# Reworking the first twelve microseconds of a fused attention and feed-forward kernel: head 0 loaded and rounded by halves of its tokens, head 1 loaded into other memory, one score moved behind other work

## The chip, the core and the metric

The kernel runs on one core of a Trainium2 chip. The metric is the device time of one execution in microseconds (us), the median of several runs. The core has a matrix engine (TensorE, PE in the profile; its weight loads are PEld), a vector engine (VectorE, DVE), a scalar engine (ScalarE, ACT), GpSimd (POOL), and SyncE (SP), which here only issues DMA transfers. Every engine works through its own program in order, and semaphores tie the programs together.

## The reference

Sixteen heads (2 batches of 8) of masked attention over 768 tokens of 64 values, then two feed-forward networks. The part that matters here is the attention:

```python
q_bits = (np.einsum('bhsd,dk->bhsk', q, proj) > 0)      # proj: 64 x 6
k_bits = (np.einsum('bhsd,dk->bhsk', k, proj) > 0)
mask = q_bucket[:, :, :, None] == k_bucket[:, :, None, :]   # all 6 bits agree
scores = scale * np.matmul(q, k.transpose(0, 1, 3, 2))
scores = np.where(mask, scores, -1000000000.0)
attn = np.exp(scores - max); attn = attn / (sum(attn) + 1e-09)
out = np.matmul(attn, v)
```

Behind it come `h = x @ w_in; (h - tanh(h)) @ w_out` on 1536 x 512, and four experts of `relu(x @ w1) @ w2`, weighted by normalized probabilities.

## The kernel before

Matrix products run in a rounded 32-bit format (fp32r). To keep accuracy each operand is split into its rounded value (`..._hi`) and the remainder (`..._lo`). Of a head, queries and keys lie transposed, 64 rows by 768 tokens, and are loaded twice, onto rows 0 to 63 and rows 64 to 127, by `load_halves`.

Per head the steps are these. `q_round` and `k_round` (on ACT for heads 0 and 1, on POOL after that) write `q_hi` and `k_st`. `q_rest` and `k_rest` write the remainders `q_lo` (rows 0 to 63) and `k_st` (rows 64 to 127). `bits` on PE multiplies these by four constant matrices made from `proj` (`projq_h0`, `projq_hl`, `projk_ll`, `projk_hh`); it gives the bits of queries and keys for 384 tokens at a time in two banks of the accumulation memory. `take_bits` on DVE turns them into a large number or zero, and SP carries them by DMA (`spread_bits`, with `spread_keys`) to rows 64 to 127 of `q_lo` and `k_hi`. There the product of the scores adds the mask for nothing. For head 0 alone DVE writes the bits straight to those places, without a DMA (lines 1123 and 1126).

A head has six tiles of 128 queries. For each tile PE computes `score` (line 1415, four matmuls), DVE runs `clamp` (line 1027), which copies and takes the extreme of each row, ACT takes the exponential (line 735), PE transposes the result in `turn` (line 1426, six transposes, 1.5 blocks of 512 columns), ACT rounds each block (line 742), and DVE's `rest_turned` (line 1034) computes the block's remainder. `weigh` (line 1445) then multiplies the blocks by the values, in parts of six matmuls in head 0's time. The score runs two tiles ahead of `turn`. There are two places for scores; the bits of the next head take one of them once per head, which is why the order around tile 1 or 2 is special (`slot_of`, `side_slot`).

The order on each engine is written out by hand in `pair`. `first` is true in head 0 alone, `qt` is the tile. In head 0 PE runs after each `turn` of tile 1 the bits of head 1, and the scores of head 1 (from the call at `qt == 4`) wait for `spread_ready`, the landing of head 1's three spread DMAs.

Ahead of head 0 stands a prologue. SP issues the two loads of `proj`, the two of head 0's queries, then waits for `q_lo_ready` before head 1's queries go into the same `q_raw`. ACT issues the two loads of head 0's keys. DVE clears memory, waits for `proj`, builds the four matrices (lines 999 to 1020), takes both remainders of head 0 whole (lines 1115 and 1119), and after PE's `bits` writes the bits of head 0. PE meanwhile runs 7 matmuls on zeros (line 1481). POOL fills constants and then prepares head 1: `q_scale`, `q_rest`, `k_rest`.

Of the kernel before, what the change touches and what calls it, by code (L numbers as in the profile page):

```python
# [42 lines left out]
def lsh_attention_two_ffn(nc, qT, kT, vP, proj, w_in, w_out, probs, w1, w2, out):  # L43
# [23 lines left out]
    with ExitStack() as whole:  # L67
# [79 lines left out]
        p_loaded = sem("p_loaded")  # L147
        const_ready = sem("const_ready")
# [58 lines left out]
        def load_halves(engine, to, rows, loaded):  # L207
            for lanes in (slice(0, D), slice(D, P)):
                engine.dma_start(to[lanes, :], rows).then_inc(loaded, 16)

# [110 lines left out]
        with nc.Block() as block:  # L321
            @block.sync
            def _(sp):
                def load_q(h):
                    wait(sp, q_lo_ready, h)
                    load_halves(sp, q_raw, head_of(qT, h), q_loaded)

                def load_k(h):
                    wait(sp, k_lo_ready, h)
                    if isinstance(h, int) and h == 1:  # L330
                        sp.wait_ge(k_hi0_ready, 1)
                    load_halves(sp, k_raw, head_of(kT, h), k_loaded)
# [113 lines left out]
            def _(pool):  # L446

                pool.memset(proj_f32[:], 0.0).then_inc(const_ready, 1)
# [9 lines left out]
                def q_scale(h):  # L458

                    pool.wait_ge(q_loaded, 32 * h + 32)  # L460
# [3 lines left out]
                    pool.tensor_scalar(q_raw[:], q_raw[:], QSCALE, 1.0, ALU.mult,  # L464
                                       ALU.mult).then_inc(q_scaled, 1)
# [8 lines left out]
                def q_rest(h, b):  # L474
                    pool.wait_ge(q_scaled, h)
                    pool.wait_ge(q_hi_ready, h + 1)
                    pool.wait_ge(k_hi_ready, h + 1)
                    pool.tensor_tensor(q_lo[b][0:D, :], q_raw[0:D, :], q_hi[b][0:D, :].bitcast(F32),
                                       ALU.subtract).then_inc(q_lo_ready, 1)

                def k_round(h, b):
                    pool.wait_ge(k_loaded, 32 * h + 32)
# [5 lines left out]
                def k_rest(h, b):  # L488
                    pool.wait_ge(k_hi_ready, h + 1)
                    pool.wait_ge(q_lo_ready, h + 1)  # L490
                    pool.tensor_tensor(k_st[b][D:P, :], k_raw[D:P, :], k_st[b][D:P, :].bitcast(F32),
# [144 lines left out]

                q_scale(1)
# [84 lines left out]
            def _(act):  # L722
                def q_round(h, b):

                    act.wait_ge(q_loaded, 32 * h + 32)
                    act.activation(q_hi[b][:], q_raw[:], ACT.Copy, scale=QSCALE).then_inc(q_hi_ready, 1)

                def k_round(h, b):
                    act.wait_ge(k_loaded, 32 * h + 32)
                    wait(act, score_full, QT * (h - 1))  # L730
                    act.activation(k_st[b][:], k_raw[:], ACT.Copy).then_inc(k_hi_ready, 1)
# [260 lines left out]
            def _(dve):  # L992

                dve.memset(x_f32[:, 0:HALF], 0.0).then_inc(zeros_ready, 1)
                dve.memset(q_lo[0][D:P, :].bitcast(F32), 0.0)
                dve.wait_ge(p_loaded, 32)
                dve.wait_ge(const_ready, 1)
                for block in range(0, P, BLOCK):
# [3 lines left out]

                    dve.memset(bit_from[block:block + BLOCK, :],
                               TINY if (block < D) == (block % D > 0) else 0.0)
                dve.wait_ge(proj_ready, P // BLOCK)
                ks, qs = slice(0, D), slice(D, P)
                dve.memset(projk_hh[:, qs].bitcast(F32), 0.0)
                dve.memset(projk_ll[:, qs].bitcast(F32), 0.0)
                dve.memset(projq_hl[:, ks].bitcast(F32), 0.0)
                dve.memset(projq_h0[0:D, ks].bitcast(F32), 0.0)  # L1010
                dve.memset(projq_h0[D:P, qs].bitcast(F32), 0.0)
# [18 lines left out]
                def rest_turned(h, qt):  # L1030
                    for m in turned_by(qt):
# [82 lines left out]
                dve.wait_ge(q_hi_ready, 1)  # L1114
                dve.scalar_tensor_tensor(out=q_lo[0][0:D, :], in0=q_raw[0:D, :], scalar=QSCALE,
                                         in1=q_hi[0][0:D, :].bitcast(F32), op0=ALU.mult,
                                         op1=ALU.subtract).then_inc(q_lo_ready, 1)
                dve.wait_ge(k_hi_ready, 1)
                dve.tensor_tensor(k_st[0][D:P, :], k_raw[D:P, :], k_st[0][D:P, :].bitcast(F32),
                                  ALU.subtract).then_inc(k_lo_ready, 1)  # L1120

                dve.wait_ge(bits_full, 1)
                dve.tensor_scalar(q_lo[0][D:P, :].rearrange("p (n c) -> p n c", n=2),
                                  slots[1][D:P, :, 0:HALF], bit_from[D:P, :], BIT,
                                  ALU.is_ge, ALU.mult)
                dve.tensor_scalar(k_hi[0][D:P, :].rearrange("p (n c) -> p n c", n=2),
                                  slots[1][0:D, :, 0:HALF], bit_from[0:D, :], BIT,
                                  ALU.is_ge, ALU.mult).then_inc(bits_taken, 1)
# [246 lines left out]
            def _(pe):  # L1375
                def bits(h, b, side, ended=None):

                    pe.wait_ge(q_lo_ready, h + 1)
# [266 lines left out]
```

## Time and profile before

| | |
|---|---|
| median of 3 runs | 1006.72 us (1006.39 to 1007.02) |
| the profiled execution: its own time | 1006.95 us |
| its span in the profile | 1005.2 us |
| PE matmul busy | 987.0 us, 98% of the span |
| DVE, ACT, POOL busy | 672.9, 462.6, 443.9 us |
| mean granted TensorE clock | 0.998 of full speed |

The span runs from the first recorded event to the last; 1.75 us of the execution's time lie outside it. Busy time of an engine does not count its waits. The chain of waits is followed back from the last instruction, and names for every stretch of time what everything later stood on.

### The profile page before, as it was taken

Reading aid. Unit: us, or ns where it says so; the run is one execution under the profiler, and the core shown is the slowest. Engines: PE = TensorE matmul, PEld = TensorE weight load, DVE = VectorE, ACT = ScalarE, POOL = GpSimd, SP = SyncE. Lnnn points to the kernel's source line nnn. Section 1 sums busy time; section 2 is a strip of 40 time slices with the busy share of each in tenths; the row PEclk is TensorE's granted clock in tenths of the full one; section 3 lists DMA queues with packets and bytes.
Section 4 is the critical chain, followed back from the end, with each engine's and each line's share of the span. In section 5 each row is a group of like instructions: output and inputs, shape, how many; then the busy total and the mean of one; then the engine's idle time right before and its main releaser. Section 6 shows DMA issues by size and latency. Waiting matters only on the chain.

```text
span 1005.2 us, 16461 instructions
## 1 busy us (share of the span) xinstructions
PE 987.0 (98%) x5408; PEld 911.3 (91%) x5408; DVE 672.9 (67%) x1119; ACT 462.6 (46%) x849; POOL 443.9 (44%) x436
## 2 busy tenths in 40 slices
PE   7999999999999999999999999999999999999998
PEld 5989999998899999999888989989889898898987
DVE  6888888887855555555896555665555655556555
ACT  4887888888444344344543323223232232322321
POOL 3677779998565373554633404123041230412100
PEclk9999999999999999999999999999999999999999
DMA  5566566662101002010020100101002010020002
GB/s 137 154 168 169 164 178 168 177 160 80 37 22 43 22 21 63 21 42 21 22 63 22 43 22 21 63 21 42 21 21 63 21 42 21 21 63 21 21 20 105
DMA packets 50724, 65.40 MB, mean 65 GB/s; under 512 B 5408, under 2 KB 32128, under 8 KB 50688
## 3 DMA queue, kind: packets, MB, share of 16 engines
q1 hardware_dynamic: 50528, 64.58, 22.9%
q10 hardware_dynamic: 160, 0.39, 0.1%
q8 instruction: 15, 0.25, 0.1%
q14 instruction: 21, 0.17, 0.1%
HBM read 44.07 MB, written 3.19 MB: 47 GB/s over the span
## 4 chain that ended last, share of the span: by engine, by line
PE 89%; DVE 5%; issue 2%; ACT 2%; DMA 1%; POOL 1%; SPq 1%; DVEq 0%; ACTq 0%
PE ps L1498 32%; PE ps L1521 25%; PE ps L1529 11%; PE ps L1415 6%; PE ps L1445 6%; PE ps L1426 6%; PE ps L1389 2%; DVE xq_lo L1078 1%; DVE xq_raw L1066 1%; DVE hb L1193 0%; DMA q_lo<-k_st 0%; DMA proj_raw<-in_proj 0%; DVE acc L1207 0%; ACT wd_hi L783 0%; DVE acc L1220 0%
## 5 line engine op out<-in xcount | busy, mean ns | idle before, releaser
L1498 PE MATMUL ps<-xq_hi,wu_lo 128*128 128x384 f32 x672 | 227.0, 338 | 2.3 <-DVE xq_lo L1078 1.1
L1498 PE MATMUL ps<-xq_hi,wu_hi 128*128 128x384 f32 x672 | 226.2, 337 | 0.0
L1498 PE MATMUL ps<-xq_lo,wu_hi 128*128 128x384 f32 x672 | 226.1, 336 | 0.0
L1224 DVE SCALAR_TENSOR_TENSOR acc<-ps,p_norm,acc 128x512 f32<-128x512 f32 x180 | 135.0, 750 | 100.9 <-PE ps L1521 95.3
L589 POOL TENSOR_TENSOR wu_lo<-wu_raw,wu_hi 128x768 fp32r<-128x768 f32 (+1 forms) x48 | 103.9, 2186 | 219.0 <-ACT wu_hi L779 219.0
L1521 PE MATMUL ps<-wd_lo,g_hi 128*128 128x512 f32 x384 | 150.9, 393 | 0.0
L1521 PE MATMUL ps<-wd_hi,g_hi 128*128 128x512 f32 x384 | 150.9, 393 | 0.0
L1521 PE MATMUL ps<-wd_hi,g_lo 128*128 128x512 f32 x384 | 150.6, 392 | 0.0
L1498 PEld LDWEIGHTS ps<-xq_hi,wu_lo 128*128 128x128 f32 x672 | 126.1, 188 | 8.4 <-ACT hb L845 1.7
L1498 PEld LDWEIGHTS ps<-xq_lo,wu_hi 128*128 128x128 f32 x672 | 126.2, 188 | 3.9
L924 ACT ACTIVATE g_hi<-hb 128x384 fp32r<-128x384 f32 x96 | 50.5, 526 | 165.5 <-DVE hb L1182 100.7
L1498 PEld LDWEIGHTS ps<-xq_hi,wu_hi 128*128 128x128 f32 x672 | 126.1, 188 | 0.0
L656 POOL TENSOR_TENSOR g_lo<-hb,g_hi 128x384 fp32r<-128x384 f32 x64 | 71.7, 1122 | 109.1 <-ACT g_hi L855 109.1
L1034 DVE TENSOR_TENSOR pT_lo<-ps,pT_hi 128x512 fp32r<-128x512 f32 x144 | 94.7, 685 | 18.9 <-ACT pT_hi L742 18.5
L735 ACT ACTIVATE prob<-prob,neg_max 128x768 f32<-128x768 f32 x96 | 90.3, 941 | 25.9 <-DVE prob L1027 24.8
L1027 DVE TENSOR_SCALAR_CACHE_REDUCE prob<-ps 128x768 f32<-128x768 f32 x96 | 90.7, 945 | 4.2 <-PE ps L1415 4.2
L1529 PE MATMUL ps<-g_hi,wd_lo 128*128 128x384 f32 x256 | 86.4, 337 | 3.2 <-DVE acc L1207 1.6
L1521 PEld LDWEIGHTS ps<-wd_hi,g_hi 128*128 128x128 f32 x384 | 72.1, 188 | 16.7
L1529 PE MATMUL ps<-g_hi,wd_hi 128*128 128x384 f32 x256 | 86.1, 336 | 0.0
L1529 PE MATMUL ps<-g_lo,wd_hi 128*128 128x384 f32 x256 | 85.9, 336 | 0.0
L742 ACT ACTIVATE pT_hi<-ps 128x512 fp32r<-128x512 f32 x144 | 80.4, 594 | 11.2 <-PE ps L1426 10.3
L1521 PEld LDWEIGHTS ps<-wd_hi,g_lo 128*128 128x128 f32 x384 | 72.1, 188 | 12.5
(123 smaller groups left out, 1757.1 us busy)
## 6 DMA issues: line engine op xcount, KB each, us to landing
wu_raw<-in_w SPq DMA_DIRECT2D x64, 128.0 KB, 3.0
wd_raw<-in_w SPq DMA_DIRECT2D x16, 512.0 KB, 3.5
q_raw<-in_qT SPq DMA_DIRECT2D x32, 192.0 KB, 3.3
k_raw<-in_kT SPq DMA_DIRECT2D x30, 192.0 KB, 3.3
wu_raw<-in_w_in SPq DMA_DIRECT2D x32, 128.0 KB, 2.3
wd_raw<-in_w_out SPq DMA_DIRECT2D x8, 512.0 KB, 3.7
v_raw<-in_vP SPq DMA_DIRECT2D x16, 192.0 KB, 2.8
inv_rows<-inv_dram SPq DMA_DIRECT2D x16, 192.0 KB, 3.4
```

The costliest lines, as they stand in the source:

```text
L589: rest = pool.tensor_tensor(wu[par][1][:, slots, :, :], wu_raw[:, slots, :, :], wu[par][0][:, slots, :, :].bitcast(F32), ALU.subtract)
L656: pool.tensor_tensor(g_lo[par][:, f, l * HALF:(l + 1) * HALF], hb[:, h, :], g_hi[par][:, f, l * HALF:(l + 1) * HALF].bitcast(F32), ALU.sub ...
L735: act.activation(prob[t % 3][:], prob[t % 3][:], ACT.Exp, bias=neg_max[:, t:t + 1], scale=-1.0, accum_out=total[:, t:t + 1]).then_inc(exp_ ...
L742: act.activation(pT_hi_flat[:, m * BANK:(m + 1) * BANK], turn_ps[m % 3], ACT.Copy).then_inc(pT_hi_ready, 1)
L1027: dve.tensor_scalar(prob[t % 3][:], score_ps[slot][:, 0:S], MASKED, None, ALU.min, ALU.min, accum_out=neg_max[:, t:t + 1]).then_inc(clampe ...
L1034: dve.tensor_tensor(pT_lo_flat[:, cols], turn_ps[m % 3], pT_hi_flat[:, cols].bitcast(F32), ALU.subtract).then_inc(pT_lo_ready, 1)
L1224: dve.scalar_tensor_tensor(out=part_of, in0=source, scalar=scale, in1=part_of, op0=ALU.mult, op1=ALU.add).then_inc(down_taken, 1)
L1415: mm = pe.matmul(score_ps[slot_of(b, qt, first)][:, k0:k1], x[:, rows], y[:, k0:k1], start=m == 0, stop=m == 1)
L1426: mm = pe.transpose(turn_ps[m % 3][:, at * P:(at + 1) * P], prob[t % 3][:, k * P:(k + 1) * P], ident[:])
L1498: mm = pe.matmul(to, w[:, wslot, k, :], x[:, xslot, k, :], start=start and k + m == 0, stop=k == 1 and m == 2, skip_group_check=not start)
L1521: mm = pe.matmul(to, x[:, f, rows], y[:, f, :], start=f + m == 0, stop=f == FC - 1 and m == 2)
L1529: mm = pe.matmul(to, x[:, f, rows], y[:, f, cols], start=f + m == 0, stop=f == FC - 1 and m == 2)
```

## The change

It touches only what runs ahead of head 0 and in head 0.

- Head 0's loads are cut by tokens (`load_first`): half 0 (tokens 0 to 383), half 1. The queries go onto rows 0 to 63 alone. SP issues both halves of the queries and one of the keys' four pieces, ACT the other three. The two loads of `proj` move from SP's queue to POOL's, ahead of POOL's constants.
- Head 1's raw queries and keys go into the first 2 x 768 columns of `acc`, an output accumulator not in use yet, so that SP need not wait for `q_raw` to be free. The calls `q_raw_of` and `k_raw_of` pick the place.
- ACT rounds head 0 by halves (`first_round`): queries onto rows 0 to 63, keys, then the queries again onto rows 64 to 127 from rows 0 to 63.
- The remainders of head 0 are taken by halves, the queries' by DVE, the keys' by POOL (before both whole on DVE).
- DVE's clears of `bit_from` and of the four matrices stand ahead of the wait for `proj`.
- PE's `bits` of head 0 waits per half and signals per half; DVE writes the bits by halves, keys before queries. The first score waits for both halves of the keys' bits and the first half of the queries'; tile 1 waits for the second half as well.
- In head 0 DVE takes head 1's bits after the remainder of block 1 and before that of block 2 (before ahead of both).
- In head 0 PE computes the score asked for at tile 4, head 1's first, after `weigh` and `turn` of tile 4 (before ahead of both).
- 6 matmuls on zeros in place of 7.

```diff
+        def load_first(engine, to, rows, loaded, n, lane=0):
+            lanes = slice(lane * D, lane * D + D)
+            engine.dma_start(to[lanes, tokens(n)], rows[:, tokens(n)]).then_inc(loaded[n], 16)
...
-                load_halves(sp, proj_raw, proj, p_loaded)
-                load_q(0)
-                load_q(1)
+                for n in range(2):
+                    load_first(sp, q_raw, qT[0], q0_loaded, n)
+                load_first(sp, k_raw, kT[0], k0_loaded, 1)
+                load_halves(sp, q_raw_of(1), head_of(qT, 1), q_loaded)
+                load_halves(sp, k_raw_of(1), head_of(kT, 1), k_loaded)
                 load_v(0)
-                load_k(1)
                 spread_beside(1, 1)
                 load_q(2)
...
             def _(pool):
+                load_halves(pool, proj_raw, proj, p_loaded)
                 pool.memset(proj_f32[:], 0.0).then_inc(const_ready, 1)
...
+                for n in range(2):
+                    if n == 0:
+                        pool.wait_ge(const_ready, 3)
+                        pool.wait_ge(k0_hi_first, 1)
+                    else:
+                        pool.wait_ge(k_hi_ready, 1)
+                    pool.tensor_tensor(k_st[0][D:P, tokens(n)], k_raw[D:P, tokens(n)],
+                                       k_st[0][D:P, tokens(n)].bitcast(F32),
+                                       ALU.subtract).then_inc(k0_lo_ready if n == 0 else k_lo_ready, 1)
+                pool.wait_ge(k_lo_ready, 1)
                 q_scale(1)
...
+                def first_round(n):
+                    act.wait_ge(q0_loaded[n], 16)
+                    act.activation(q_hi[0][0:D, tokens(n)], q_raw[0:D, tokens(n)], ACT.Copy,
+                                   scale=QSCALE).then_inc(q0_hi_first if n == 0 else q_hi_ready, 1)
+                    act.wait_ge(k0_loaded[n], 32)
+                    act.activation(k_st[0][:, tokens(n)], k_raw[:, tokens(n)],
+                                   ACT.Copy).then_inc(k0_hi_first if n == 0 else k_hi_ready, 1)
+                    act.activation(q_hi[0][D:P, tokens(n)], q_raw[0:D, tokens(n)], ACT.Copy,
+                                   scale=QSCALE).then_inc(q0_hi_beside, 1)
...
-                load_halves(act, k_raw, head_of(kT, 0), k_loaded)
-                q_round(0, 0)
-                k_round(0, 0)
+                for lane in range(2):
+                    load_first(act, k_raw, kT[0], k0_loaded, 0, lane)
+                load_first(act, k_raw, kT[0], k0_loaded, 1, 1)
+                for n in range(2):
+                    first_round(n)
...
+                        if first and qt == 2:
+                            rest_turned(h, 1, only=1)
                         if qt == 1 + first:
                             if more:
                                 take_bits(h + 1, side_slot(b, first))
...
-                        if not (first and qt == 0):
+                        if first and qt == 2:
+                            rest_turned(h, 1, only=2)
+                        elif not (first and qt == 0):
                             rest_turned(h - (qt == 0), (qt - 1) % QT)
...
+                for n in range(2):
+                    dve.wait_ge(q0_hi_first if n == 0 else q_hi_ready, 1)
+                    dve.scalar_tensor_tensor(out=q_lo[0][0:D, tokens(n)], in0=q_raw[0:D, tokens(n)], scalar=QSCALE,
+                                             in1=q_hi[0][0:D, tokens(n)].bitcast(F32), op0=ALU.mult,
+                                             op1=ALU.subtract).then_inc(q0_lo_first if n == 0 else q_lo_ready, 1)
...
+                dve.wait_ge(bits0_first, 1)
+                first_bits(0, k_hi, ks, k0_bits_first)
+                first_bits(0, q_lo, qs, q0_bits_first)
                 dve.wait_ge(bits_full, 1)
+                first_bits(1, k_hi, ks, bits_taken)
+                first_bits(1, q_lo, qs, q0_bits_last)
...
+                        if at_zero(h):
+                            pe.wait_ge(q0_hi_beside, n + 1)
+                            pe.wait_ge(q_lo_ready if n else q0_lo_first, 1)
+                            pe.wait_ge(k_lo_ready if n else k0_lo_ready, 1)
...
-                        if qt != 1 + first:
+                        if qt != 1 + first and not (first and qt == 4):
                             next_score()
...
-                        if qt == 1 + first:
+                        if qt == 1 + first or (first and qt == 4):
                             next_score()
```

The order on DVE from the last matrix step to the start of head 0 and through the bits of head 1. `q_lo`, `k_st` are the remainders of head 0, `q_lo<-ps` and `k_hi<-ps` its bits, `bits_kq` the bits of head 1, `pT_lo` the remainders of turned blocks. Before:

```order
L1020 TENSOR_TENSOR projq_hl<-proj_f,projq_hl 64x64
L1115 SCALAR_TENSOR_TENSOR q_lo<-q_raw,q_hi 64x768
L1119 TENSOR_TENSOR k_st<-k_raw,k_st 64x768
L1123 TENSOR_SCALAR q_lo<-ps,bit_from 64x768
L1126 TENSOR_SCALAR k_hi<-ps,bit_from 64x768
L1027 TENSOR_SCALAR prob,neg_max<-ps 128x768 x3
L1034 TENSOR_TENSOR pT_lo<-ps,pT_hi 128x512
L1027 TENSOR_SCALAR prob,neg_max<-ps 128x768
L1042 TENSOR_SCALAR bits_kq<-ps,bit_from 128x768
L1034 TENSOR_TENSOR pT_lo<-ps,pT_hi 128x512 x2
```

In the change, the same place:

```order
L1070 TENSOR_TENSOR projq_hl<-proj_f,projq_hl 64x64
L1170 SCALAR_TENSOR_TENSOR q_lo<-q_raw,q_hi 64x384 x2
L1175 TENSOR_SCALAR k_hi<-ps,bit_from 64x384
L1175 TENSOR_SCALAR q_lo<-ps,bit_from 64x384
L1175 TENSOR_SCALAR k_hi<-ps,bit_from 64x384
L1175 TENSOR_SCALAR q_lo<-ps,bit_from 64x384
L1077 TENSOR_SCALAR prob,neg_max<-ps 128x768 x3
L1084 TENSOR_TENSOR pT_lo<-ps,pT_hi 128x512
L1077 TENSOR_SCALAR prob,neg_max<-ps 128x768
L1084 TENSOR_TENSOR pT_lo<-ps,pT_hi 128x512
L1092 TENSOR_SCALAR bits_kq<-ps,bit_from 128x768
L1084 TENSOR_TENSOR pT_lo<-ps,pT_hi 128x512
```

The keys' remainder has left DVE, the rest of head 0's steps are in halves, and `bits_kq` stands one `pT_lo` later.

The order on PE in head 0, from `turn` of tile 3 (the six transposes that write from `prob`) to `turn` of tile 4. The products of `k_hi`, `q_lo` and `k_st`, `q_hi` are a score, those of `pT_lo`, `pT_hi` with `v_st` are `weigh`. Before:

```order
L1426 MATMUL ps<-ident,prob 128x128 x6
L1415 MATMUL ps<-k_hi,q_lo 128x512
L1415 MATMUL ps<-k_hi,q_lo 128x256
L1415 MATMUL ps<-k_st,q_hi 128x512
L1415 MATMUL ps<-k_st,q_hi 128x256
L1445 MATMUL ps<-pT_lo,v_st 128x384
L1445 MATMUL ps<-pT_hi,v_st 128x384
L1445 MATMUL ps<-pT_lo,v_st 128x384
L1445 MATMUL ps<-pT_hi,v_st 128x384
L1445 MATMUL ps<-pT_lo,v_st 128x384
L1445 MATMUL ps<-pT_hi,v_st 128x384
L1426 MATMUL ps<-ident,prob 128x128 x6
```

In the change:

```order
L1493 MATMUL ps<-ident,prob 128x128 x6
L1512 MATMUL ps<-pT_lo,v_st 128x384
L1512 MATMUL ps<-pT_hi,v_st 128x384
L1512 MATMUL ps<-pT_lo,v_st 128x384
L1512 MATMUL ps<-pT_hi,v_st 128x384
L1512 MATMUL ps<-pT_lo,v_st 128x384
L1512 MATMUL ps<-pT_hi,v_st 128x384
L1493 MATMUL ps<-ident,prob 128x128 x6
L1482 MATMUL ps<-k_hi,q_lo 128x512
L1482 MATMUL ps<-k_hi,q_lo 128x256
L1482 MATMUL ps<-k_st,q_hi 128x512
L1482 MATMUL ps<-k_st,q_hi 128x256
```

The score, head 1's first, has moved behind one part of `weigh` and one `turn`.

## Rows read from the trace of the kernel before

**Rows 1.** The page, busy time and share of each engine
```profile
PE 987.0 (98%) x5408; PEld 911.3 (91%) x5408; DVE 672.9 (67%) x1119; ACT 462.6 (46%) x849; POOL 443.9 (44%) x436
```
**Rows 2.** PE's waits, whole span: releaser, total us, times, longest
```profile
PE ps L1415 <- DVE k_hi L1126: 2.1, 1, 2.1
PE ps L1389 <- DVE k_st L1119: 2.0, 1, 2.0
...
PE ps L1426 <- DVE pT_lo L1034: 1.6, 2, 1.3
...
PE ps L1415 <- issue: 0.8, 1, 0.8
```
**Rows 3.** The chain, first 14 us: start us, us, what
```profile
1.40 3.51 DMA proj_raw<-in_proj
...
4.93 0.17 DVE proj_f L999 x2
...
6.46 0.19 DVE projq_h L1012
...
7.51 0.95 DVE q_lo L1115
...
8.49 0.97 DVE k_st L1119
...
9.60 1.65 PE ps L1389 x8
...
11.27 1.02 DVE q_lo L1123
...
12.30 1.02 DVE k_hi L1126
...
13.37 0.98 PE ps L1415 x4
```
**Rows 4.** The chain, 15 to 29 us
```profile
15.48 1.62 PE ps L1415 x4
17.10 1.16 PE ps L1426 x6
...
19.62 1.31 PE ps L1389 x6
...
20.96 1.02 DVE bits_kq L1042
...
22.63 0.44 PE ps L1426 x2
...
25.14 0.79 issue
25.93 0.94 PE ps L1415 x4
26.86 1.05 PE ps L1445 x6
27.92 0.66 PE ps L1426 x6
28.57 0.70 PE ps L1415 x4
```
**Rows 5.** Windows: stretch, us, busy (x) of five engines, granted clock, DMA
```profile
14.50:15.00 0.50, 0.50 (x4) 0.27 (x2) 0.50 (x1) 0.46 (x1) 0.00 (x0) 0.59 0.00 0
...
17.50:18.00 0.50, 0.50 (x5) 0.50 (x4) 0.50 (x1) 0.01 (x1) 0.47 (x1) 0.50 0.02 0
```
**Rows 6.** Timeline of SP: the last spread DMA of head 1
```profile
22.53 0.60 SPq L352 DMA_DIRECT2D k_hi<-bits_kq  x1
```
**Rows 7.** Groups by form: op, shapes, count, busy us, mean ns
```profile
L1193 DVE TENSOR_TENSOR hb<-hb,tanh_h 128x384 f32<-128x384 f32 x48 | 35.4, 738 | 3.3 <-ACT tanh_h L827 1.9
...
L1193 DVE TENSOR_TENSOR hb<-ps,tanh_h 128x384 f32<-128x384 f32 x16 | 8.9, 555 | 8.0 <-ACT tanh_h L827 7.9
```
**Rows 8.** Groups by form on POOL and ACT
```profile
L504 POOL TENSOR_TENSOR v_st<-v_raw,v_st 128x384 fp32r<-128x384 f32 x16 | 16.2, 1014 | 1.3
```

More of the change, by code:

```diff
@@ L147, in lsh_attention_two_ffn @@
         p_loaded = sem("p_loaded")
+        q0_loaded = [sem(f"q0_loaded{n}") for n in range(2)]
+        k0_loaded = [sem(f"k0_loaded{n}") for n in range(2)]
+        q0_hi_first, k0_hi_first = sem("q0_hi_first"), sem("k0_hi_first")
+        k0_lo_ready = sem("k0_lo_ready")
+        q0_lo_first = sem("q0_lo_first")
+        q0_hi_beside = sem("q0_hi_beside")
+        bits0_first, k0_bits_first = sem("bits0_first"), sem("k0_bits_first")
+        q0_bits_first, q0_bits_last = sem("q0_bits_first"), sem("q0_bits_last")
         const_ready = sem("const_ready")
@@ L324, in load_q @@
                 def load_q(h):
-                    wait(sp, q_lo_ready, h)
+                    wait(sp, q_lo_ready, 1 if isinstance(h, int) and h == 2 else h)
+                    if isinstance(h, int) and h == 2:
+                        sp.wait_ge(q0_hi_beside, 2)
                     load_halves(sp, q_raw, head_of(qT, h), q_loaded)
                 def load_k(h):
-                    wait(sp, k_lo_ready, h)
-                    if isinstance(h, int) and h == 1:
+                    wait(sp, k_lo_ready, 1 if isinstance(h, int) and h == 2 else h)
+                    if isinstance(h, int) and h == 2:
                         sp.wait_ge(k_hi0_ready, 1)
@@ L474, in q_rest @@
                 def q_rest(h, b):
+                    if isinstance(h, int) and h == 1:
+                        pool.wait_ge(q_lo_ready, h)
                     pool.wait_ge(q_scaled, h)
@@ L995, in _ @@
                 dve.memset(q_lo[0][D:P, :].bitcast(F32), 0.0)
+                ks, qs = slice(0, D), slice(D, P)
+                for block in range(0, P, BLOCK):
+                    dve.memset(bit_from[block:block + BLOCK, :],
+                               TINY if (block < D) == (block % D > 0) else 0.0)
+                dve.memset(projk_hh[:, qs].bitcast(F32), 0.0)
+                dve.memset(projk_ll[:, qs].bitcast(F32), 0.0)
+                dve.memset(projq_hl[:, ks].bitcast(F32), 0.0)
+                dve.memset(projq_h0[0:D, ks].bitcast(F32), 0.0)
+                dve.memset(projq_h0[D:P, qs].bitcast(F32), 0.0)
                 dve.wait_ge(p_loaded, 32)
@@ L1028, in clamp, with rest_turned @@
                                       ALU.min, accum_out=neg_max[:, t:t + 1]).then_inc(clamped, 1)
-                def rest_turned(h, qt):
-                    for m in turned_by(qt):
+                def rest_turned(h, qt, only=None):
+                    for m in turned_by(qt) if only is None else (only,):
                         cols = slice(m * BANK, (m + 1) * BANK)
@@ L1111, in pair, with first_bits @@
                             invert(h - 1, 1 - b)
[L1114 to L1120, printed above, removed]
-                dve.wait_ge(bits_full, 1)
[L1123 to L1128, printed above, removed]
+                for n in range(2):
[3 more added lines that the diff above has]
+                                             op1=ALU.subtract).then_inc(q0_lo_first if n == 0 else q_lo_ready, 1)
+                def first_bits(n, to, own, done):
+                    dve.tensor_scalar(to[0][D:P, tokens(n)], slots[1][own, n, 0:HALF], bit_from[own, :], BIT,
+                                      ALU.is_ge, ALU.mult).then_inc(done, 1)
+                dve.wait_ge(bits0_first, 1)
+                first_bits(0, k_hi, ks, k0_bits_first)
+                first_bits(0, q_lo, qs, q0_bits_first)
+                dve.wait_ge(bits_full, 1)
+                first_bits(1, k_hi, ks, bits_taken)
+                first_bits(1, q_lo, qs, q0_bits_last)
                 clamp(0, 0, 0)
@@ L1403, in score @@
                             pe.wait_ge(k_hi0_ready, 1)
+                            pe.wait_ge(k0_bits_first, 1)
+                            pe.wait_ge(q0_bits_first, 1)
+                    if at_zero(h) and qt == 1:
+                        pe.wait_ge(q0_bits_last, 1)
                     if qt == SIDE + first:
```

46 lines of the change are left out of this document (24 added, 22 removed).

## The prediction

> **What bounds the kernel now.** I began with the page: PE is busy for 98% of the span [rows 1]. A kernel in that state is shortened only by PE work taken out or by PE idle time taken out. The change takes out one matmul on zeros, which only fills a wait, so everything hangs on idle time. PE's waits came next. Three of the longest lie in the first 26 us: 2.0 us for the remainders of head 0 (line 1119), 2.1 us for its bits (line 1126), and 1.3 of the 1.6 us for a block's remainder (line 1034). A wait of 0.8 us that ends with "issue" stands there too [rows 2]. Then I followed the chain through this stretch. Up to 13.37 us it is a serial prologue: the load of `proj` lands at 4.91, the matrices take until 7.48, two remainders on DVE until 9.46, eight matmuls from 9.60 to 11.25, two writes of bits on DVE until 13.32, first score at 13.37 [rows 3]. From 15.48 to 29 us the chain is nearly all PE, with two holes: DVE's `bits_kq` from 20.96 with the remainder behind it, until PE goes on at 22.63, and the 0.79 us ahead of the score at 25.93 [rows 4]. Nothing in that chain calls the last one's releaser by name. The spread DMA issued at 22.53 [rows 6] does: its semaphore is what that score waits for in the code, and 25.93 is 3.40 us behind its issue. From 25.93 on the chain is PE back to back, so what matters is how early PE gets there and how much of its work is by then done.
>
> The windows add one thing. The granted TensorE clock is 1.00 until 14.5 us, averages 0.59 in the next half microsecond, and is still 0.50 in the one up to 18.0, that is 1.2 in place of 2.4 GHz [rows 5]. Ahead of the fall PE sat idle from 11.25 to 13.37 us. Under it one score takes 1.62 us and one `turn` 1.16, against 0.70 and 0.66 later [rows 4].
>
> **The change part by part.** Sums are against the profiled execution, 1006.95 us with a span of 1005.20 and 1.75 outside it; that is 0.23 above the median of the runs, 1006.72.
>
> *Matrices.* Four clears of `bit_from` and five of the matrices leave the stretch behind `proj`. Before it took from 4.93 to 7.48, 2.55 us. What stays: four small scalings, of which two took 0.17 us of the chain, so 0.4 with 0.1 for the wait behind them, and the copies and differences from 6.46 to 7.48, 1.02 us [rows 3]. Sum 1.5, gain 1.0. The clears now run while DVE waits for `proj` anyway; if `proj` came 1 us earlier that cover would begin to go.
>
> *Remainders.* PE waited for two on DVE, 0.95 and 0.97 us, 1.98 in the chain with its gaps [rows 3]. It now waits for half of one. A 384-column operation on DVE takes 0.555 [rows 7], so PE starts at 4.93 + 1.5 + 0.55 + 0.15 = 7.15 or so, not at 9.60. Gain here 1.4. POOL does the keys' halves at 1.01 us each [rows 8]; the first needs ACT's rounding of the first half of keys.
>
> *ACT and the loads.* `proj` took 3.51 us from 1.40 to 4.91 [rows 3]. By the same latency, with issues 0.6 apart [rows 6], the first queries land at about 4.2, the first keys at 4.8, the last keys at 5.4. Six ACT halves at 0.5, an estimate a little under DVE's 0.555 [rows 7], run from 4.2 to 7.3. The first keys are rounded near 5.3 and the last near 6.8, so POOL's remainders run from 5.3 to 6.3 and from 6.8 to 7.8; both are in time for PE's 7.15 and 7.85. So these cost nothing, hidden behind DVE's matrices; with that cover gone, each would cost its own lateness, at most the 1.0 of one POOL half.
>
> *Bits on PE.* DVE can begin after four matmuls, not eight: half of 1.65 us less the drain that stays, gain 0.7. *Bits on DVE.* Two writes took 1.03 each. The first score now waits for three halves. A half costs 0.51 by proportion and 0.62 if 0.2 of an operation is fixed; I take 0.6, three are 1.8, gain 0.2. The fourth half runs under the first score, and the first clamp needs that score anyway.
>
> These give 3.3 us: first score at 10.1 in place of 13.37.
>
> *What may take it back.* (a) `proj` on POOL's queue: no DMA of POOL's is in this trace. Bounds: it lands as on SP, at 4.9, or, if each of the two issues holds the queue for twice SP's 0.6, about 1.2 later. I take 0.1, since the two loads are tiny and the queue is empty; POOL's own constants move behind the issues, and only `proj_f`'s clear is waited for, long before 4.9. (b) DVE and POOL now both run two-input operations on the same memory. In the trace such a DVE operation with both inputs there averages 738 ns, the same one with one input from the accumulation memory 555 [rows 7], so something on the order of 0.2 us an operation, more when it meets a POOL operation head on. POOL's two halves run from 5.3 to 6.3 and 6.8 to 7.8, DVE's differences and both query halves from 5.9 to 7.6. Bounds: nothing, or DVE stands still for both, 1.9 us. I take 0.5.
>
> The Trainium skill (SBUF — State Buffer, Who interferes with whom) says that a VectorE instruction with two SBUF inputs and a GpSimd instruction that reads SBUF exclude each other, the later one blocking until the first is done. This case's trace agrees in kind (738 against 555 ns). By the rule at its worst for this order, DVE loses the 1.9 us above, and the first score stands near 12.
>
> First score then at 10.7, gain 2.7.
>
> *The clock.* PE's gap between bits and score shrinks from 2.12 us (11.25 to 13.37) to about 1.7, and the matmuls on zeros end just ahead of the bits. If the clock stays at 2.4 GHz, PE saves 1.62 - 0.70 and 1.16 - 0.66, 1.4 us. But `bits_kq` on DVE then has one block's remainder more ahead of it (22.63 less 21.98, 0.65 us), and DVE's clamps and ACT's exponentials become what is late next. Bounds 0 and 1.4; I take 0.7.
>
> *Remainder ahead of bits_kq.* It removes PE's wait until 22.63, but the score that follows is held by the spread DMAs, 3.95 us behind the end of `bits_kq`. Alone it gains nothing. What it does is let PE be done sooner with the work that lies ahead of that score.
>
> *Score behind weigh and turn.* This turns the wait for the spread DMAs into work: when the score starts, 1.05 + 0.66 = 1.71 us of matmuls [rows 4] are already done. Does it fit? From the end of head 1's bits PE has `turn`, two scores, `turn`, `weigh`, `turn`: 3 x 0.66 + 2 x 0.70 + 1.05 = 4.4 us, and the landing comes 1.02 + 3.95, 5.0 us behind it. It fits if DVE's remainders come in time; two of them stand behind clamps, and I leave 0.1 for that. Gain 1.6; bounds 0.6 and 1.7.
>
> *Head 1's loads.* SP issues them behind head 0's, with no wait. Landing near 7 to 8 us, rounded by ACT until 9.5, POOL's three steps (its two remainders are twice the 1.01) done by 14. PE wants them at about 15.8. Hidden, with about 2 us to spare.
>
> Sum: 2.7 + 0.7 + 1.6 = 5.0. 1006.95 - 5.0 = 1001.95 for a profiled execution, and for the median 1006.72 - 5.0 = **1001.7 us**. The rest of the kernel is PE back to back or moves as a whole.
>
> **The rivals.**
>
> 1. *All mechanisms work, size as above* (first score 10 to 11.3, reorder at least 1.2): 1000.8 to 1002.8. Chance 0.62.
> 2. *DVE and POOL block each other fully*, as in the skill's rule above. For it: the 738 ns. Against it: POOL may come second and wait, and its second half is not needed before DVE's first two writes of bits. Gain 1.4 + 0.7 + 1.6 = 3.7: 1003.0. Chance 0.15.
> 3. *The clock stays high and DVE's prologue is not disturbed*: 3.3 + 1.4 + 1.7 = 6.4, 1000.3. Chance 0.09.
> 4. *The gain in the prologue is absorbed*: head 1's data or the spread DMAs are late by as much (all first loads now crowd the queues), or the clock falls in a worse place. Then only part of the reorder stays, gain under 2: 1004.8 to 1006.7. Against it: head 1's steps have 2 us to spare. Chance 0.09.
> 5. *Slower.* One mechanism: `proj` on POOL's queue. Nothing of head 0 on DVE or PE can start without it. Each microsecond behind 4.9 is lost one for one, and the total gain of 5.1 without delay is gone when it lands at 10 us; 2.5 us worse than that gives 1009.2. The longest latency that the rows show is 3.51 us, and this needs over 9. Chance 0.05.
>
> The Trainium skill (DMA: Bandwidth & Descriptors, Latency and other measured facts) gives about 1 us to the first byte for a DMA issued from GpSimd and 0.6 for the others. No run here shows it yet; by it `proj` would be 0.4 us later than I have it, an estimate.
>
> **How the numbers follow.** The forecast is the first case, 1001.7. The range leaves out the slower case, the worst half of the fourth and the best of the third, and takes in full blocking with a `proj` 1 us late: 1000.2 to 1004.2. Two microseconds, 0.2%, is about what a measurement of this kernel can tell from no change. Faster by more holds cases 1 to 3 and a small part of 4: 0.88. Within it: most of 4, 0.08. Slower by more: 0.04, nearly all of case 5.
>
> **What the profile after would show.** First score (line 1482) at 10.7 us, 10 to 12; head 0's first `bits` matmul near 7.2; `proj` landing near 5. The granted clock at 1.00 from 14.5 to 18. DVE's two query halves about 0.55 us each, or over 1 us where POOL runs. Head 1's first score directly behind a `turn` with at most 0.3 us idle, where 0.79 stood. PE idle in the first 26 us down by some 4 us. The prediction is wrong if `proj` lands after 6, if DVE waits for POOL for over 1.5 us, or if PE waits anew in head 0 for a remainder ahead of `weigh`.

## The result and the profile after

The changed kernel takes 1002.36 us (median of 6 runs, 1002.05 to 1002.95), the kernel before, timed beside it, 1006.54 (6 runs). The ratio is 0.9958, 95% interval [0.9947, 0.9968]: 4.2 us faster. The forecast was 1001.7, in a range of 1000.2 to 1004.2. The profiled execution took 1002.28 us, with a span of 1000.5, against 1006.95 and 1005.2. Of these 4.7 us, 0.5 are a wait of PE's for a spread DMA between 30 and 100 us that this one profile of before has and the other has not; the medians' 4.2 are the number to explain.

The chain after, from the load of `proj` to head 1's first score, to be read beside [rows 3, 4] (start us, us, what):

```profile
2.04 2.99 DMA proj_raw<-in_proj
...
5.06 0.40 DVE proj_f L1058 x4
...
5.67 0.94 DVE projk_hh L1063
...
7.20 0.94 DVE projq_hl L1070
...
8.18 0.56 DVE q_lo L1170
...
8.99 0.95 PE ps L1449 x4
...
11.26 0.62 DVE k_hi L1175
...
11.92 0.98 PE ps L1482 x4
...
18.56 0.93 DVE bits_kq L1092
...
20.96 0.61 DVE pT_lo L1084
21.57 0.14 issue
21.70 1.31 PE ps L1512 x6
23.01 0.71 PE ps L1493 x6
23.72 1.41 PE ps L1482 x8
```

The first score stands at 11.92 us, not at 13.37. That is 1.45 us where I had 2.7. Two steps on DVE are long, 0.94 in the chain at lines 1063 and 1070. Further down, from 16.4 to 21.6, the chain now runs over DVE, with no spread DMA in it. `weigh` starts at 21.70 and head 1's first score follows `turn` at 23.5 without a gap. Before, that score started at 25.93 with 1.71 us more of PE's work, the `weigh` and `turn` that now lie ahead of it, still to do.

PE's waits in the first 26 us after, to be read beside [rows 2] (releaser, total us, times, longest):

```profile
PE ps L1449 <- DVE q_lo L1170: 1.7, 1, 1.7
...
PE ps L1482 <- DVE k_hi L1175: 1.3, 1, 1.3
...
PE ps L1512 <- DVE pT_lo L1084: 0.5, 1, 0.5
```

The waits of 2.0 and 2.1 us are 1.7 and 1.3, the 1.3 for a remainder and the 0.8 with "issue" are gone, and a new 0.5 ahead of `weigh` has come. In all PE is idle for 5.43 of the first 26 us, 7.75 before. The two windows of [rows 5] read 1.00 in the granted clock now:

```profile
14.50:15.00 0.50, 0.48 (x4) 0.16 (x2) 0.27 (x2) 0.50 (x3) 0.42 (x2) 1.00 0.90 264
...
17.50:18.00 0.50, 0.50 (x5) 0.50 (x4) 0.50 (x3) 0.50 (x2) 0.00 (x0) 1.00 0.00 0
```

The timelines of DVE and POOL between 5 and 9 us show what the long steps are (start us, us, engine, line, op, tiles, shapes, count). DVE:

```profile
5.48 0.19 DVE L1062 CAST projq_h<-proj_f 64x64 fp32r<-64x64 f32 x1
...
5.59 1.02 DVE L1063 CAST projk_hh<-proj_f 128x64 fp32r<-128x64 f32 x1
...
7.12 1.02 DVE L1070 TENSOR_TENSOR projq_hl<-proj_f,projq_hl 64x64 fp32r<-64x64 f32 x1
```

POOL:

```profile
5.56 1.00 POOL L670 TENSOR_TENSOR k_st<-k_raw,k_st 64x384 fp32r<-64x384 f32 x1 [1.88 <-ACT k_st L766]
...
6.99 1.07 POOL L670 TENSOR_TENSOR k_st<-k_raw,k_st 64x384 fp32r<-64x384 f32 x1 [0.43 <-ACT k_st L766]
```

A cast of 64 columns that takes 0.18 us elsewhere took 1.02, and it ended at 6.61, 0.05 behind the end of POOL's first remainder at 6.56. The difference that takes 0.22 us elsewhere took 1.02 and ended at 8.14, 0.08 behind the end of POOL's second at 8.06. It looks as if each waited out a POOL operation; e1 and e7 below test that. Together they lost 1.02 - 0.18 + 1.02 - 0.22 = 1.64 us.

### The profile page after: what moved, and what is told of

Same layout as the page of the kernel before. It is cut to its first block, busy times and chain, and to the rows that moved or that the text cites. A ratio compares the mean times of both kernels' runs of the same rounds, so it can differ in the third digit from the quotient of the medians.

```text
span 1000.5 us, 16473 instructions
## 1 busy us (share of the span) xinstructions
PE 985.2 (98%) x5406; PEld 909.7 (91%) x5406; DVE 672.9 (67%) x1121; ACT 462.7 (46%) x853; POOL 446.9 (45%) x440
## 4 chain that ended last, share of the span: by engine, by line
PE 89%; DVE 5%; issue 2%; ACT 2%; POOL 1%; DMA 0%; DVEq 0%; ACTq 0%; POOLq 0%
PE ps L1565 32%; PE ps L1588 26%; PE ps L1596 11%; PE ps L1512 7%; PE ps L1482 6%; PE ps L1493 6%; PE ps L1449 2%; DVE xq_lo L1128 1%; DVE xq_raw L1116 1%; DVE hb L1248 0%; DVE acc L1262 0%; DVE pT_lo L1084 0%; ACT prob L783 0%; ACT wd_hi L831 0%; DMA proj_raw<-in_proj 0%
```

## The experiments

All times are medians of 5 to 11 runs. The kernel before was timed beside them: 1006.81 beside e1 to e4, 1006.65 beside e5 to e8, 1006.52 beside e9 to e12. The ratios are against these; they are taken from all the executions and can differ a little from the ratio of the medians. Each execution lists its mean granted clock. A fall as in [rows 5] brings that mean to 0.998; 0.999 or 1.000 means that the clock did not fall so long anywhere.

### Both key remainders on DVE (e1)

```diff
                 for n in range(2):
                     ...  # the queries' half n
+                    dve.wait_ge(k0_hi_first if n == 0 else k_hi_ready, 1)
+                    dve.tensor_tensor(k_st[0][D:P, tokens(n)], k_raw[D:P, tokens(n)],
+                                      k_st[0][D:P, tokens(n)].bitcast(F32),
+                                      ALU.subtract).then_inc(k0_lo_ready if n == 0 else k_lo_ready, 1)
```

POOL's two remainders are taken out.

> The change with both halves of head 0's key remainders on DVE instead of POOL. Theory (DVE and POOL exclude each other): the two operations that took 1.02 us in the changed kernel, the cast of projk_hh and the last difference of projq_hl, are back at 0.18 and 0.22, the matrices are done at about 6.6 us, four halves of remainders follow at 0.55, the first score starts at about 10.8 in place of 11.92, and the time is about 1.1 us below the changed kernel's 1002.4: 1001.2. Rival (the crowded DMA or something else in the memory slows DVE): the long operations stay long, DVE has two operations more, first score at 12.9 or later, 1003.3.

1001.87 us, ratio 0.9948 [0.9934, 0.9961]. DVE's timeline:

```profile
5.70 0.18 DVE L1055 CAST projk_hh<-proj_f 128x64 fp32r<-128x64 f32 x1
...
6.40 0.22 DVE L1062 TENSOR_TENSOR projq_hl<-proj_f,projq_hl 64x64 fp32r<-64x64 f32 x1
```

Both steps are short again and the first score stands at 10.96, 0.96 earlier, although DVE has two operations more. The loads are issued as in the change and at the same times, so they are not what made the two long. The time is 0.5 below the changed kernel's first timing (0.8 if each is taken against the kernel before beside it), less than the 1.1 expected, in the direction of the theory. The profiled executions differ by 0.87.

### POOL's first remainder held until the matrices are done (e7)

```diff
                         pool.wait_ge(const_ready, 3)
+                        pool.wait_ge(proj_ready, P // BLOCK + 2)
                         pool.wait_ge(k0_hi_first, 1)
```

> The change with POOL's first remainder held until DVE has finished the matrices. Nothing else differs. Exclusion theory: the cast and the last difference are short again, matrices done at 6.6; the blocking now falls on a query half or on POOL, first score at 11.2 to 11.6, time 0.3 to 0.7 below the changed kernel: 1001.9. Rival (something other than POOL slows DVE): the two stay at 1.02 us and POOL's delay is added, 1003.0 or more.

1001.58 us, ratio 0.9949 [0.9935, 0.9962]. A wait was added and the kernel got faster, by 0.5 to 0.9 us, by which of the change's two timings (this one and e10) and against which kernel before one counts. The matrices are done at 6.56, the first score stands at 11.10. The blocking did not go, it moved to pairs whose order costs less. DVE, then POOL:

```profile
6.59 1.82 DVE L1171 SCALAR_TENSOR_TENSOR q_lo<-q_raw,q_hi 64x384 fp32r<-64x384 f32 x2
```

```profile
6.71 2.58 POOL L671 TENSOR_TENSOR k_st<-k_raw,k_st 64x384 fp32r<-64x384 f32 x2 [3.02 <-DVE projq_hl L1071]
```

Two halves that take 0.55 and 1.0 us each alone took 1.82 and 2.58 for the pair: each engine waited for the other in turn. POOL's two took 1.3 us each, DVE's 0.55 and 1.35.

### The loads of proj back on SP (e8)

```diff
-                load_halves(pool, proj_raw, proj, p_loaded)
...
+                load_halves(sp, proj_raw, proj, p_loaded)
                 for n in range(2):
                     load_first(sp, q_raw, qT[0], q0_loaded, n)
```

> The change with the two loads of proj back at the head of SP's queue. They land at 4.9 in place of 5.04; head 0's queries land 1.3 us later, near 5.4, ACT's roundings and POOL's remainders move back by as much. If POOL's queue costs little, the two differ by less than 0.5 us, either way: 1002.0 to 1002.9. If ACT's order makes the queries' lateness count in full: 1003.5.

1000.99 us, ratio 0.9944 [0.993, 0.9957]: better than e1 and e7, against my expectation. Two things come together ahead of the remainders. On POOL's queue the first issue started at 1.30 us and `proj` was usable at 5.06; on SP's it starts at 0.75 and DVE starts at 4.55. And with the queries 1.1 us later (ACT's first rounding starts at 5.03, not 3.93), POOL's first remainder starts at 6.11, behind the end of the matrices at 6.00, so that nothing in them is blocked. The blocking falls on the remainders instead (POOL's pair takes 2.60 us, DVE's second half 0.77). This does not show why the median is lower: in this profile the first score stands at 11.25, no sooner than in e7, because the matmuls on zeros ran until about 8.5 us and the first bits stood behind them.

### Both repairs at once (e9), and the changed kernel again (e10)

e9 has the edits of e8 and of e1.

> The change with both repairs: the loads of proj at the head of SP's queue and both halves of the key remainders on DVE. If POOL's blocking and the late matrices were the two losses, nothing of DVE's is over 0.6 us ahead of the first clamp, the first score starts at 10.2 to 10.8 and the time is 1000.5. If proj on SP has already taken all there is (DVE waits for the queries that come later), it is within 0.3 of 1001.0.

1000.98 us, ratio 0.9945 [0.9932, 0.9959], the same as e8. Its profiled execution has the first score at 10.30, but no median gain over e8 shows. The two are as good as any version found: 1.1 us below the change in its timing beside e9, 1.4 below its first.

> The changed kernel as it is, beside the others on this chip: 1002.4, the cast of projk_hh and the last difference of projq_hl again at about 1.02 us.

1002.12 us, ratio 0.9954 [0.9941, 0.9968]. In this execution `proj` came 0.4 us later, the first score stands at 12.35, and the blocked operations are others:

```profile
5.93 1.03 DVE L1062 CAST projq_h<-proj_f 64x64 fp32r<-64x64 f32 x1
...
7.43 0.98 DVE L1068 TENSOR_TENSOR projq_h<-proj_f,projk_hh 64x64 fp32r<-64x64 f32 x1
```

The profiles of e2, e3 and e6, which leave this stretch as the change has it, show the same pair, at 0.94 to 1.00 us each. It is whichever DVE operation meets POOL's, not those two as such; my expectation named the wrong ones.

### The score back ahead of weigh and turn (e2)

```diff
-                        if qt != 1 + first and not (first and qt == 4):
+                        if qt != 1 + first:
```

The other condition goes back likewise.

> The change with head 1's first score again ahead of weigh and turn of tile 4. Theory: the score waits for the spread DMAs (3.4 us behind the last issue, so until 23.4) with 1.7 us less work done; the time rises by 1.6, to 1004.0. Rival (DVE's remainders hold the work that was moved ahead anyway, as the 0.75 us wait ahead of weigh in the changed kernel shows): the rise is 0.8 to 1.0, 1003.3.

1003.55 us, ratio 0.9969 [0.9957, 0.9981]: 1.2 above the change, between the two forecasts. The chain shows why, and where the moved score had hidden the DMA:

```profile
19.50 0.48 SPq L373
...
20.03 3.02 DMA k_hi<-bits_kq
...
23.15 0.94 PE ps L1482 x4
```

PE waits 2.0 us for this DMA and starts the score at 23.15, some 0.3 sooner than in the change but with 1.71 us less done. One of the six executions has a mean clock of 0.998, and a span of 1003.0 us where the other five have 1001.5 to 1001.9.

### Head 1's bits ahead of both remainders again (e3)

```diff
-                        if first and qt == 2:
-                            rest_turned(h, 1, only=1)
...
-                        if first and qt == 2:
-                            rest_turned(h, 1, only=2)
-                        elif not (first and qt == 0):
+                        if not (first and qt == 0):
```

> The change with head 1's bits taken ahead of both remainders again. Theory A (DVE's chain of clamps and remainders bounds head 0, the spread DMAs don't): bits_kq starts some 0.4 us sooner and PE waits for the remainder of block 1 as before, but PE has slack there; within 0.3 us of the changed kernel, 1002.1 to 1002.7. Theory B (PE's earlier turn counts): the time rises by up to 1.2, the wait before, to 1003.6.

1003.51 us, ratio 0.9963 [0.9949, 0.9977], 1.15 above the change: theory B. The chain:

```profile
18.32 1.02 DVE bits_kq L1092
19.34 0.61 DVE pT_lo L1084
...
19.99 0.44 PE ps L1489 x2
20.43 0.71 PE ps L1478 x4
...
22.88 1.28 PE ps L1508 x6
```

PE's wait of 1.3 us for the remainder is back. It delays the score behind it to 20.43 (18.81 in the change), hence its clamp and its remainders on DVE, hence `weigh`, which starts at 22.88, not 21.70: 1.18 us, the whole rise.

### Only the two reorderings, on the kernel before (e5)

The two edits above, applied to the kernel before, with its prologue left as it was.

> The kernel before with the two reorderings of head 0 alone (score behind weigh and turn, one remainder ahead of head 1's bits), the prologue as it was. Theory: their gain doesn't need the prologue; 1.6 less, 1004.9, with a granted clock that still falls at 14.5. Rival (the slow clock stretches PE's work so that it no longer fits ahead of the spread DMAs): 1.0 or less, 1005.5.

1005.06 us, ratio 0.9982 [0.9973, 0.9991]: 1.6 faster, as the theory had it. The clock fell in six of the eleven executions and made no clear difference (medians 1005.07 with the fall, 1004.84 without).

### PE's gap filled, on the kernel before (e4)

```diff
                 bits(0, 0, slots[1])
+                for _ in range(3):
+                    pe.matmul(o_ps[:, 0:HALF], x_f32[:, 0:P], x_f32[:, 0:HALF], start=True, stop=True)
```

> The kernel before with three matmuls on zeros between head 0's bits and the first score, which fill some 1.9 of PE's 2.1 us of idle time there. Nothing of their product is used. If the fall of the clock costs what I booked, the granted clock stays at 1.00 from 14.5 to 18 us and the time falls by 0.7: 1005.8. If PE's time there counts in full, by 1.4: 1005.1. If DVE's and ACT's chain hides it, or the clock falls all the same, no change: 1006.5.

1006.57 us, ratio 0.9996 [0.9987, 1.0005]: no change. The fill did what it was to do:

```profile
14.50:15.00 0.50, 0.50 (x5) 0.35 (x3) 0.45 (x1) 0.27 (x1) 0.00 (x0) 1.00 0.00 0
```

The clock stays at 2.4 GHz, but the time saved is handed back in a wait of 0.9 us ahead of head 1's bits. The chain shows what holds them: head 1's keys, loaded into memory that was free only then. ACT rounds them ahead of head 0's exponentials and must wait for them, so its exponentials and then DVE's clamps come late. POOL's remainder of the same keys ended at 19.55, 0.25 ahead of the bits, and would have held them next.

```profile
11.00 3.71 DMA k_raw<-in_kT
...
14.73 0.85 ACT k_st L731
...
19.80 1.31 PE ps L1389 x6
```

### Head 1 loaded early, on the kernel before (e11), and with the gap filled (e12)

```diff
-                load_q(1)
+                load_halves(sp, q_raw_of(1), head_of(qT, 1), q1_loaded)
+                load_halves(sp, k_raw_of(1), head_of(kT, 1), k1_loaded)
                 load_v(0)
-                load_k(1)
```

The two helpers are those of the change; head 1 counts on semaphores of its own.

> The kernel before with head 1's raw queries and keys loaded early into acc, nothing else. Head 1's remainders on POOL then end some 5 us sooner. Theory (two covers lie over each other, the slow clock on PE and head 1's remainders on POOL): taking this one alone leaves PE slow until 18 us, the bits of head 1 still start near 19.5, no change to 0.3 us, 1006.4. Rival (head 1's lateness alone bounds this stretch): 0.7 to 1.1 less, 1005.7.

1004.85 us, ratio 0.9986 [0.9977, 0.9996]: 1.7 faster by the medians, 1.4 by the ratio. My theory of two covers said no change; the rival said 0.7 to 1.1. The profiled execution, 1005.76 us, is one in which the clock fell:

```profile
13.60 4.03 PE ps L1430 x12
...
19.64 1.07 PE ps L1404 x6
...
25.41 0.94 PE ps L1430 x4
```

Twelve matmuls of three scores take 4.03 us, and head 1's bits start at 19.64, where they stood before (19.62), although POOL's remainders for them were ready at 14.81. That part is the theory of two covers as written.

> The kernel before with head 1 loaded early into acc and the three matmuls on zeros between head 0's bits and the first score, whose product is not used. Each alone: nothing or little. Theory (two covers): together the bits of head 1 start at about 18.5 in place of 19.6 and the time falls by 1.1, to 1005.5. Rival (the clock is worth nothing here): as with the early load alone.

1005.12 us, ratio 0.9987 [0.9978, 0.9996]. By the medians the fill adds nothing to the early load. In the profiled execution the clock did not fall:

```profile
18.87 1.07 PE ps L1404 x6
...
24.62 0.94 PE ps L1430 x4
```

Over e4's profile, which is filled too, the early load starts head 1's bits at 18.87, not 19.80, and its first score at 24.62, not 26.05: 1.4 us. Over e11's profile, where the clock fell, both come 0.8 us sooner. The medians hide this, because the clock did not fall in every execution of e11, nor stay up in every one of e12. Sorted by the mean clock of each execution:

| | 0.999 or more | 0.998 or less |
|---|---|---|
| before, beside these | 1006.62 (10 executions) | 1006.48 (11) |
| e11 | 1004.65 (6; 1004.59 to 1004.85) | 1005.88 (5; 1005.39 to 1006.54) |
| e12 | 1004.94 (8; 1004.65 to 1005.71) | 1006.20 (3) |

In the kernel before the fall costs nothing, by its own executions too. With head 1 loaded early it goes with 1.2 us. The early load brings 0.6 us where the clock falls and 2.0 where it stays. So neither forecast holds: the two covers lie over each other for the most part, and the rival's 0.7 to 1.1 is the price for neither group. This sorting was done on the finished runs and is not an edit of its own, and where in an execution without a profile the clock fell isn't known.

### The change without the early load of head 1 (e6)

```diff
-                load_halves(sp, q_raw_of(1), head_of(qT, 1), q_loaded)
-                load_halves(sp, k_raw_of(1), head_of(kT, 1), k_loaded)
+                sp.wait_ge(q_lo_ready, 1)
+                sp.wait_ge(q0_hi_beside, 2)
                 load_halves(sp, q_raw, head_of(qT, 1), q_loaded)
                 load_v(0)
+                sp.wait_ge(k_lo_ready, 1)
+                sp.wait_ge(k_hi0_ready, 1)
                 load_halves(sp, k_raw, head_of(kT, 1), k_loaded)
```

`q_raw_of` and `k_raw_of` give `q_raw` and `k_raw` for every head.

> The change with head 1's raw queries and keys loaded into the same memory as head 0's, after it is free, as before. Theory: head 1's remainders on POOL end near 20 us, where PE wants its bits at 17.0; PE waits 2 to 3 us there and the time rises to about 1005. Rival (the loads were not on the path): no change, 1002.4.

1005.95 us, ratio 0.9993 [0.9984, 1.0002]: 3.6 to 3.8 above the change, more than the 2 to 3 expected, and almost all of the gain; what is left is not clear of no change. The first score stands at 11.46, 0.46 sooner than in the change, mostly because `proj` was usable at 4.70. Yet everything behind it is late: PE waits 2.2 us, from 14.51 to 16.74, for head 0's exponentials, which ACT takes behind the rounding of head 1's late keys. From about 18.1 the clock is at 0.50. Head 1's remainders on POOL end at 19.74:

```profile
17.91 1.83 POOL k_st L522
...
19.99 1.98 PE ps L1453 x6
```

```profile
20.00:20.50 0.50, 0.50 (x2) 0.50 (x3) 0.29 (x1) 0.50 (x2) 0.48 (x2) 0.50 0.87 256
```

Six matmuls take 1.98 us, most of it at 1.2 GHz, against 1.31 in [rows 4]. The clock fell in ten of the eleven executions; in the eleventh the time is 1005.26. So this edit takes away the early load and, with it, in nearly every execution, the clock.

## Why the prediction was right, and where it was not

The direction and the range were right; 4.2 us came where I had 5.0. That the time lies in the first case's 1000.8 to 1002.8 is in part luck. That case asked for a first score at 10 to 11.3, and it stood at 11.92; the second case, full blocking, is what happened in the prologue, and its 1003.0 was missed only because the stretch behind the first score gave more than I had booked. The prologue gave 1.25 less than forecast, the stretch from there to head 1's first score 0.4 more.

Of the signs that I named, two came: DVE waited for POOL for over 1.5 us (1.64), and PE waits anew in head 0 for a remainder ahead of `weigh` (0.5). By my own words the prediction was wrong in these two steps, though not in its time. PE's idle time in the first 26 us fell by 2.3 us, where I had some 4; another 1.4 us was work under the low clock (the 1.62 and 1.16 of [rows 4] against 0.70 and 0.66), which counts as busy. The gap between bits and first score, which I had at about 1.7, is 1.3.

**The prologue, 2.7 forecast, 1.45 measured.** The sum without blocking was sound. With the blocking taken away by the two key remainders on DVE the first score stands at 10.96, by the load of `proj` on SP as well at 10.30, against 10.1 in my sum. The mis-sized term is (b), DVE and POOL: 0.5 taken, bounds 0 and 1.9, measured 1.64. Of my rivals it was the second that happened, at nearly its full price: the first score at 11.92 where I had "near 12". I gave it 0.15 because POOL might come second and wait. In all five profiled executions that leave this stretch as the change has it (the change, e10, e2, e3, e6) DVE was the one that waited, twice each. The rule of the Trainium skill that the prediction cites (SBUF — State Buffer, Who interferes with whom) says this of operations with two inputs, and this trace agrees for the difference at line 1070 (1.02 us in place of 0.22). The cast at line 1063 has one input in memory, and that sentence of the rule does not cover it.

**proj on POOL's queue, 0.1 forecast.** With POOL's queue and head 1's early loads it was usable at 5.06 to 5.50 us in six profiled executions, against 4.52 and 4.55 with SP in e9 and e8, and 4.93 to 5.23 in the five profiles with the prologue of before. The issue itself is no slower (0.53 to 0.74 us against 0.59 to 0.82), and the second load lands 3.0 to 3.4 us behind its issue, against 3.1 in e8 and e9; but POOL starts the first one 0.55 later. In e6, on POOL's queue without head 1's early loads, it landed after 2.6 us and was usable at 4.70. That is one execution, but the early loads may be what holds `proj` up in the others; no experiment was made of it. The Trainium skill's figures (DMA: Bandwidth & Descriptors, Latency and other measured facts), about 1 us to the first byte from GpSimd and 0.6 from the others, make 0.4 us, an estimate. No run here shows it: behind the issue POOL's landing is no longer than SP's, and the 0.55 lies ahead of it. The slower case, `proj` at 10 us, was never near.

**The clock, 0.7 forecast.** The fall disappeared as said, in every execution of the change, but the step lacked its condition. In the kernel before the clock is worth nothing (e4: 1006.57 against 1006.81, interval over 1; and the kernel's own executions with and without the fall). Behind the slow PE lay head 1's keys: their remainder ended at 19.37, 0.25 ahead of the bits. Once they come early, the fall goes with 1.2 us (e11), and 1.3 in the span of e2. How much of the change's own gain is the clock no run shows, for none of its executions fell.

**Head 1's loads, forecast as "hidden", so 0.** The step named the right slack, but only that of the kernel after. I did not ask what head 1's preparation cost in the kernel before. It is worth 0.6 us there where the clock falls and 2.0 where it stays, and without it the change gains only 0.7, which is not clear of nothing. So the 0.7 that I booked for the clock alone and the 0 for the loads are one term that neither brings by itself, and the sum came out near in spite of it: from first score to head 1's first score it took 12.56 us before and 11.56 after, 1.0 saved, plus the 1.71 of work moved ahead. I had 0.7 and 1.6, 2.3 in all; it is 2.7.

**The two reorderings, 1.6 forecast.** On the kernel before they gave 1.6. Within the change each costs 1.2 when undone, and the two cannot be added. "Alone it gains nothing" for the remainder ahead of `bits_kq` was not run alone; beside the other edit it is worth 1.15. Once the score no longer waits for the DMA, what PE waits for is `weigh`'s remainder, and that hangs on an earlier score which this edit lets start sooner. A statement about an edit alone says nothing of what it brings beside the other.

What stays open: why the clock falls in some executions of one and the same kernel and not in others (in the kernel before in 34 of the 58 timed beside the experiments). And e8 and e9 have the same median, though e9's profile has its first score 0.95 us sooner. In e8's profiled execution the matmuls on zeros took 7.21 us, against 5.90 in the change, and held up the first bits; that was e8's slowest execution, 1001.80 against a median of 1000.99. Whether its others start sooner no profile shows.

## What to carry to other kernels

Work moved from a busy engine to an idle one is free only if the first engine does not have to wait for it: here half of the prologue's gain went into two 0.2 us operations that waited out 1 us ones, and a wait added to the idle engine brought 0.5 to 0.9 us back. When an edit unblocks a chain, list what else arrives at the same point within a few tenths of a microsecond, in the kernel before as well as after; that, not the longest wait, is what the gain will be measured against. And take each edit out alone, then in pairs: parts of one change that sum on paper can be worth nothing without each other, as the clock was without the early load. Where executions of one kernel fall into two groups, sort them by what differs before comparing medians.

## What the runs showed of the hardware

- A VectorE cast with a single input in memory, 64 columns, waited out a GpSimd subtraction (1.02 us in place of 0.18). It is not only operations with two inputs in memory that are blocked. Operations that read the accumulation memory were not: the writes of bits took 0.61 to 0.62 us each in the change, beside POOL operations too.
- The same kernel ran with and without a fall of the granted clock: in the kernel before 24 of 58 executions have a mean of 0.999 or more, 34 have 0.998 or less, and their median times are 1006.66 and 1006.75.
- In e8's profile the matmuls on zeros load their weights 0.64 us apart up to 7.26 us. In the change they do so only up to 4.7 us, then six come in 1.92 us, 0.32 apart: half the spacing. The column of the granted clock reads 1.00 throughout in both, so in the first microseconds it did not show the two levels that the spacing shows. The first two lines and the window are e8's, the line between is the change's.

```profile
6.62 0.34 PEld L1548 LDWEIGHTS ps<-x_f 128*128 128x128 f32 x1 [0.30 <-issue]
7.26 0.67 PEld L1548 LDWEIGHTS ps<-x_f 128*128 128x128 f32 x2 [0.30 <-issue]
```

```profile
4.71 1.92 PEld L1548 LDWEIGHTS ps<-x_f 128*128 128x128 f32 x6 [0.30 <-issue]
```

```profile
6.00:7.00 1.00, 1.00 (x3) 0.65 (x2) 0.55 (x1) 0.98 (x3) 0.89 (x1) 1.00 0.84 264
```
